# Splitting expert weights one piece at a time, with the low part written over the raw piece

### What is the reference?

```python
for t in range(S):
    y[:, :, t] = einsum('bhd,bhde->bhe', q[:, :, t], state)
    v_old = einsum('bhde,bhd->bhe', state, kt)
    state = state + bt * einsum('bhd,bhe->bhde', kt, vt - v_old)
...
x = ((x @ w_a) * (x @ w_b)) @ w_out
...
e_idx = argmax(x @ w_gate + modality_bias[modality_id], axis=1)
h = maximum(x[mask] @ w1[e], 0.0)
out[mask] = gate_w[mask, None] * (h @ w2[e])
```

### What does the change do?

Raw places go from three to four and high places from two to three; the low part has no places of its own and is written over the raw piece (four and three in the memory of seven). A load into a raw place therefore waits until the low store out of it has landed, and is issued one piece later in GpSimd's list. ScalarE's and VectorE's lists hold the pieces one at a time and not in pairs. VectorE's at_form (which frees the bank that the kq products write) moves ahead of sub_part 2, of a low piece and, after slot 1, of norm_root. The rest of the slot's lists is spread in the same manner.

```diff
-RAW_PLACES = 3
+RAW_PLACES = 4
+HI_PLACES = 3
...
         raw = rb.take(RAW_PLACES, SPLIT2)
-        s_raw_hi = rb.take(2, SPLIT2)
-        s_raw_lo = rb.take(2, SPLIT2)
-        s_hi = [s_raw_hi[:, i, :].bitcast(F32R) for i in range(2)]
-        s_lo = [s_raw_lo[:, i, :].bitcast(F32R) for i in range(2)]
+        s_raw_hi = rb.take(HI_PLACES, SPLIT2)
+        s_hi = [s_raw_hi[:, i, :].bitcast(F32R) for i in range(HI_PLACES)]
+        s_lo = [raw[:, i, :].bitcast(F32R) for i in range(RAW_PLACES)]
...
             def hi_expert(j):
                 act.wait_ge(s_raw[j % RAW_PLACES], 16 * (j // RAW_PLACES + 1))
-                if j >= 2:
-                    act.wait_ge(s_hs[j % 2], 16 * (j // 2))
-                copy(s_hi[j % 2], raw[:, j % RAW_PLACES, :]).then_inc(S["hi"], 1)
+                if j >= HI_PLACES:
+                    act.wait_ge(s_hs[j % HI_PLACES], 16 * (j // HI_PLACES))
+                copy(s_hi[j % HI_PLACES], raw[:, j % RAW_PLACES, :]).then_inc(S["hi"], 1)
...
-                hi_pieces(c, 0, 1)
+                hi_piece(c, 0)
                 a_copy(d, 0)
-                hi_pieces(c, 1, 2)
                 g_split(d, 0)
+                hi_piece(c, 1)
                 a_copy(d, 1)
-                hi_pieces(c, 2, 4)
                 g_split(d, 1)
+                hi_piece(c, 2)
                 if norm < GROUPS:
                     square(norm)
-                hi_pieces(c, 4, 6)
                 a_copy(d, 2)
+                hi_piece(c, 3)
...
             def lo_expert(j):
                 dve.wait_ge(S["hi"], ND + j + 1)
-                if j >= 2:
-                    dve.wait_ge(s_ls[j % 2], 16 * (j // 2))
-                dve.tensor_tensor(s_lo[j % 2], raw[:, j % RAW_PLACES, :], s_hi[j % 2].bitcast(F32), ALU.subtract
-                                  ).then_inc(S["lo"], 1)
+                dve.tensor_tensor(s_lo[j % RAW_PLACES], raw[:, j % RAW_PLACES, :],
+                                  s_hi[j % HI_PLACES].bitcast(F32), ALU.subtract).then_inc(S["lo"], 1)
...
-                lo_pieces(c, 0, 1)
+                lo_piece(c, 0)
                 sub_part(c, 0)
                 g_form(d, 0)
                 if c == 1:
                     lo_dense(6)
                 g_split(d, 0)
+                lo_piece(c, 1)
                 if run:
                     v_scale(c)
-                lo_pieces(c, 1, 2)
                 sub_part(c, 1)
                 g_form(d, 1)
-                lo_pieces(c, 2, 4)
                 if c == 1:
                     for i in range(7, 9):
                         lo_dense(i)
                 g_split(d, 1)
+                lo_piece(c, 2)
+                if c == 1:
+                    for i in range(9, 14):
+                        lo_dense(i)
                 if norm < GROUPS:
                     norm_sum(norm)
                     norm_guard(norm)
                 if c == 1:
-                    for i in range(9, 14):
-                        lo_dense(i)
-                sub_part(c, 2)
-                lo_pieces(c, 4, 6)
-                if norm < GROUPS:
                     norm_root(norm)
                 if c + 3 < PAIRS:
                     at_form(c + 3)
+                sub_part(c, 2)
+                lo_piece(c, 3)
+                if c > 1 and norm < GROUPS:
+                    norm_root(norm)
                 g_form(d, 2)
...
                 g_split(d, 2)
-                lo_pieces(c, 6, 8)
+                lo_piece(c, 4)
                 sub_part(c, 3)
                 if run:
                     r_sub(c)
                     kq_mask(c)
+                lo_piece(c, 5)
                 sub_part(c, 4)
...
             def load_expert_piece(j):
                 if j >= RAW_PLACES:
-                    pool.wait_ge(S["lo"], ND + j - RAW_PLACES + 1)
+                    pool.wait_ge(s_ls[j % RAW_PLACES], 16 * (j // RAW_PLACES))
                 pool.dma_start(raw[:, j % RAW_PLACES, :], we_in[j]).then_inc(s_raw[j % RAW_PLACES], 16)
...
-                pool.dma_start(ws_hi[e, c], s_hi[j % 2].bitcast(F32)).then_inc(s_hs[j % 2], 16)
-                pool.dma_start(ws_lo[e, c], s_lo[j % 2].bitcast(F32)).then_inc(s_ls[j % 2], 16)
+                pool.dma_start(ws_hi[e, c], s_hi[j % HI_PLACES].bitcast(F32)).then_inc(s_hs[j % HI_PLACES], 16)
+                pool.dma_start(ws_lo[e, c], s_lo[j % RAW_PLACES].bitcast(F32)).then_inc(s_ls[j % RAW_PLACES], 16)
...
                     store_expert_piece(j)
-                    if j + RAW_PLACES < MORE:
-                        load_expert_piece(j + RAW_PLACES)
+                    if 1 <= j and j - 1 + RAW_PLACES < MORE:
+                        load_expert_piece(j - 1 + RAW_PLACES)
 
             def slot(c):
-                expert_piece_moves(c, 0, 8)
+                expert_piece_moves(c, 0, 7)
                 if c % 2 == 0 and c // 2 + 1 < GROUPS:
                     triangle(c // 2 + 1)
-                expert_piece_moves(c, 8, 10)
+                expert_piece_moves(c, 7, 8)
                 if c + 1 < PAIRS:
                     load_row(c + 1)
-                expert_piece_moves(c, 10, 12)
+                expert_piece_moves(c, 8, 12)
```

More of the change, by code:

```diff
@@ L231, in build @@
         da0 db0 da1 db1 do0 do1 do2
-        lsb ost small wt0 wt1 wt2 wt3 wt4 wt5 wt6 wgm wgh wgl rch rexp rex rpe rtab grow tabmm raw0 raw1 raw2 hi lo wdone hs0 hs1 ls0 ls1 rord
+        lsb ost small wt0 wt1 wt2 wt3 wt4 wt5 wt6 wgm wgh wgl rch rexp rex rpe rtab grow tabmm raw0 raw1 raw2 raw3 hi lo wdone hs0 hs1 hs2 ls0 ls1 ls2 ls3 rord
         w1p0 w1p1 w1p2 w1p3 w2p0 w2p1 w2p2 w2p3 aside cx0 cx1 cxtr cxh cxl h1 hh hl omm osb gcur sc0 sc1 tabs pch"""
@@ L238, in build @@
         s_wt = [S[f"wt{i}"] for i in range(PARTS)]
-        s_raw = [S["raw0"], S["raw1"], S["raw2"]]
-        s_hs, s_ls = [S["hs0"], S["hs1"]], [S["ls0"], S["ls1"]]
+        s_raw = [S["raw0"], S["raw1"], S["raw2"], S["raw3"]]
+        s_hs, s_ls = [S["hs0"], S["hs1"], S["hs2"]], [S["ls0"], S["ls1"], S["ls2"], S["ls3"]]
         s_cx, s_sc = [S["cx0"], S["cx1"]], [S["sc0"], S["sc1"]]
@@ L860, in hi_expert, with hi_piece @@
                 act.wait_ge(s_raw[j % RAW_PLACES], 16 * (j // RAW_PLACES + 1))
-                if j >= 2:
-                    act.wait_ge(s_hs[j % 2], 16 * (j // 2))
-                copy(s_hi[j % 2], raw[:, j % RAW_PLACES, :]).then_inc(S["hi"], 1)
-            def hi_pieces(c, first, last):
-                for j in expert_pieces(c)[first:last]:
+                if j >= HI_PLACES:
+                    act.wait_ge(s_hs[j % HI_PLACES], 16 * (j // HI_PLACES))
+                copy(s_hi[j % HI_PLACES], raw[:, j % RAW_PLACES, :]).then_inc(S["hi"], 1)
+            def hi_piece(c, i):
+                for j in expert_pieces(c)[i:i + 1]:
                     hi_expert(j)
@@ L915, in slot @@
                 g_split(d, 2)
-                hi_pieces(c, 6, 8)
+                hi_piece(c, 4)
                 a_copy(d, 3)
+                hi_piece(c, 5)
                 if run:
@@ L920, in slot @@
                 g_split(d, 3)
-                hi_pieces(c, 8, 10)
+                hi_piece(c, 6)
+                hi_piece(c, 7)
                 a_copy(d, 4)
+                hi_piece(c, 8)
                 if run:
@@ L925, in slot @@
                 g_split(d, 4)
-                hi_pieces(c, 10, 12)
+                hi_piece(c, 9)
                 a_copy(d, 5)
+                hi_piece(c, 10)
                 g_split(d, 5)
+                hi_piece(c, 11)
                 if run:
@@ L1118, in lo_expert, with lo_piece @@
                 dve.wait_ge(S["hi"], ND + j + 1)
-                if j >= 2:
-                    dve.wait_ge(s_ls[j % 2], 16 * (j // 2))
-                dve.tensor_tensor(s_lo[j % 2], raw[:, j % RAW_PLACES, :], s_hi[j % 2].bitcast(F32), ALU.subtract
-                                  ).then_inc(S["lo"], 1)
-            def lo_pieces(c, first, last):
-                for j in expert_pieces(c)[first:last]:
+                dve.tensor_tensor(s_lo[j % RAW_PLACES], raw[:, j % RAW_PLACES, :],
+                                  s_hi[j % HI_PLACES].bitcast(F32), ALU.subtract).then_inc(S["lo"], 1)
+            def lo_piece(c, i):
+                for j in expert_pieces(c)[i:i + 1]:
                     lo_expert(j)
@@ L1222, in slot @@
                 g_split(d, 3)
+                lo_piece(c, 6)
                 if run:
@@ L1225, in slot @@
                 sub_part(c, 5)
-                lo_pieces(c, 8, 10)
+                lo_piece(c, 7)
                 if c + 1 < PAIRS:
                     s_add(c)
+                lo_piece(c, 8)
                 sub_part(c, 6)
@@ L1231, in slot @@
                 g_split(d, 4)
-                lo_pieces(c, 10, 12)
+                lo_piece(c, 9)
                 sub_part(c, 7)
+                lo_piece(c, 10)
                 g_form(d, 5)
                 g_split(d, 5)
+                lo_piece(c, 11)
                 if run:
@@ L1491, in _ @@
                 slot(c)
-            for r in range(2):
```

(6 more changed lines are left out.)

### What did one profiled run look like?

The page is one execution under the profiler, slowest core; times in us unless marked ns, Lnnn a source line. Parts: engine busy times, 40 slices in busy tenths (PEclk is TensorE's granted clock), DMA queues, the critical chain, the costliest instruction groups (busy, mean ns, idle before and its releaser), DMA issues.

```text
span 993.4 us, 28279 instructions
## 1 busy us (share of the span) xinstructions
PE 889.1 (90%) x12016; PEld 863.0 (87%) x12017; DVE 493.5 (50%) x984; ACT 268.2 (27%) x447; POOL 296.9 (30%) x553
## 2 busy tenths in 40 slices
PE   4568998989898998999998999999847999999996
PEld 4557997989898997989898998999847999999995
DVE  6959754665556754665556633343471121222211
ACT  3232132323322232322323232323301222222221
POOL 4000032433423342432434242434302223232231
PEclk9999899989999999999999998999957999999998
DMA  9973257676866578675976475445465101721141
GB/s 324 361 206 86 87 155 171 205 235 198 240 178 212 172 234 199 215 217 178 251 198 201 148 234 185 153 146 164 163 245 184 49 32 55 241 100 48 36 143 60
DMA packets 149723, 171.57 MB, mean 173 GB/s; under 512 B 100815, under 2 KB 118097, under 8 KB 148080
## 3 DMA queue, kind: packets, MB, share of 16 engines
q0 software_dynamic: 33232, 116.03, 34.8%
q1 hardware_dynamic: 116384, 53.97, 21.1%
HBM read 101.28 MB, written 69.07 MB: 171 GB/s over the span
## 4 chain that ended last, share of the span: by engine, by line
PE 57%; DVE 18%; DMA 13%; issue 6%; ACT 2%; POOL 2%; SPq 0%; DVEq 0%; ACTq 0%; POOLq 0%
DMA expert_split_scratch<-work 11%; PE pab L647 6%; PE pab L649 6%; PE pab L648 6%; PE pab L622 3%; PE pab L624 3%; PE pab L623 3%; DVE work L1068 3%; PE pto L622 3%; DVE work L1072 3%; PE pto L624 3%; PE pto L623 3%; DVE work L1121 2%; PE px L791 2%; PE pr L791 2%
## 5 line engine op out<-in xcount | busy, mean ns | idle before, releaser
L647 PE MATMUL pab<-x_hi,wbuf 128*128 128x256 f32 x864 | 257.4, 298 | 1.9 <-DVE x_lo L1130 1.9
L648 PE MATMUL pab<-x_hi,wbuf 128*128 128x256 f32 x864 | 250.6, 290 | 0.0
L649 PE MATMUL pab<-x_lo,wbuf 128*128 128x256 f32 x864 | 250.3, 290 | 0.0
L647 PEld LDWEIGHTS pab<-x_hi,wbuf 128*128 128x128 f32 x864 | 170.6, 197 | 6.4 <-DVE x_lo L1130 2.3
L648 PEld LDWEIGHTS pab<-x_hi,wbuf 128*128 128x128 f32 x864 | 171.3, 198 | 0.0
L649 PEld LDWEIGHTS pab<-x_lo,wbuf 128*128 128x128 f32 x864 | 171.1, 198 | 0.1
L1458 POOL DMA_DIRECT2D expert_split_scratch<-work x128 | 69.3, 542 | 331.8 <-DVE work L1121 323.9
L1121 DVE TENSOR_TENSOR work<-work 128x384 fp32r<-128x384 f32 x128 | 69.7, 554 | 83.9 <-DMA expert_split_scratch<-work 56.6
L622 PE MATMUL pto<-wbuf,g_hi 128*128 128x392 f32 x288 | 100.7, 350 | 2.7 <-DVE g_lo L1144 2.4
L624 PE MATMUL pto<-wbuf,g_lo 128*128 128x392 f32 x288 | 98.2, 341 | 1.1 <-issue 1.1
L623 PE MATMUL pto<-wbuf,g_hi 128*128 128x392 f32 x288 | 98.1, 341 | 0.0
(11 more groups left out here) (170 smaller groups left out, 1661.8 us busy)
## 6 DMA issues: line engine op xcount, KB each, us to landing
expert_split_scratch<-work POOLq DMA_DIRECT2D x256, 192.0 KB, 3.5
work<-we_in POOLq DMA_DIRECT2D x128, 192.0 KB, 4.2
work<-a_in POOLq DMA_DIRECT2D x12, 1792.0 KB, 9.9
wbuf<-expert_split_scratch SPq DMA_DIRECT2D x24, 384.0 KB, 6.6
wbuf<-expert_split_scratch SPq DMA_DIRECT2D x12, 768.0 KB, 9.6
work<-a_in SPq DMA_DIRECT2D x12, 512.0 KB, 5.6
inverse_in_scratch<-work SPq DMA_DIRECT2D x12, 512.0 KB, 6.3
work<-a_in SPq DMA_DIRECT2D x6, 768.0 KB, 6.7
```

The lines of the kernel that those rows point to most:

```text
L647: pe.matmul(to, w_hi, x_h, start=(k == 0), stop=False)
L648: pe.matmul(to, w_lo, x_h, start=False, stop=False)
L649: mm = pe.matmul(to, w_hi, x_l, start=False, stop=(k == KD - 1))
```

### How long did it take before?

| what | before |
| --- | --- |
| time, median of 3 runs | 989.53 us (987.9 to 997.37) |
| time of the profiled execution | 995.18 us |
| its span | 993.4 us |
| mean granted clock of TensorE | 0.952 |
| TensorE matmul busy | 889.1 us (90%) |
| TensorE idle from 120 to 680 us, summed over ten windows | 33.0 us of 560 |
| granted clock over the same windows, weighted by length | 0.96 |
| VectorE busy | 493.5 us (50%) |
| ScalarE busy | 268.2 us (27%) |
| expert stores, issue to landing | 3.5 us median, 256 of 192 KB |
| expert loads, issue to landing | 4.2 us median, 128 of 192 KB |

### Faster or slower?

Change in run time: -3.7%.

The time fell from a median of 992.5 us (four runs of the kernel before, taken beside it) to 956.12 us (954.92 to 961.51, four runs): a ratio of 0.9627, with a 95% interval of 0.9588 to 0.9665. The profiled executions have spans of 993.4 and 959.7 us.

The account below looks back on a forecast made before the run. The prediction took TensorE as the limit from 120 to 680 us. 14 us at the kq products, 5 at the first block and 6 of clock make 25; 989.5 - 25 = 965 us, range 947 to 984.

Parts of the forecast that it names:

- TensorE is the limit in the stage: From 120 to 680 us, TensorE bounds the kernel; at most 33 us of idle time and about 19 us of clock to win.
- The kq products' wait: TensorE's wait at the kq products (L543) behind VectorE's L1036: 14 of its 18.0 us would go.
- The wait before the first block: TensorE's wait at the first block (L572) behind r_sub (L1087): 5 of its 10.7 us would go.
- forecast sum of 19 us of idle time: TensorE's forecast idle gain: 14 us at the kq products and 5 us at the first block.
- The clock term: TensorE's granted clock, mean 0.96: 6 us would be given back by the calmer stage.
- forecast gain of 25 us: Whole forecast gain: 14 us at the kq products, 5 at the first block, 6 of the clock.
- A mechanism: In VectorE's list, L1036 goes ahead of low piece 3, sub_part 2 and mostly norm_root; no separate size given.
- the load's new wait: A load waits for the low store of four pieces before, which has 9 us or more against 3.5; should seldom show.
- The rival: GpSimd's stand at the triangle starves single pieces: 3 us lost in each of ten slots, ending at 995; slower by over 1%: 0.05.

### Why was the prediction right, and which steps were off?

The main cause of the measured outcome (956.12 us, a ratio of 0.9627): in the first stage, up to the last slot's transposes, the kernel before lost TensorE's time to VectorE being late in mid-slot. VectorE and ScalarE were held there by waits for the stores of expert pieces to land (104.2 us at ScalarE and 49.5 us at VectorE in the stage), and the change takes those waits off the lists that TensorE depends on. This takes both halves of the change together. The new places alone (four raw, three high, the low part over the raw piece) gave a ratio of 0.9873, the new lists alone (single pieces, with the old places) 0.9926, both 0.9627. The lists do away with the mid-slot waits: TensorE's waits for at_form and for r_sub, the two VectorE steps that release the kq products and the first block behind them, made 33.7 us before and 5.3 us in every kernel with the new lists. The places keep the waits from coming back at the slot's end, where the transposes wait for VectorE's last g_form: TensorE waited there 18.8 us with the old places, 17.3 us with one high place less, 30.9 us with one raw place less, and no time that the trace shows with four raw and three high.

- That TensorE is the limit in the stage, with idle time and clock to win: right. 20.9 us came from idle time and 13.1 us from the clock, 34.0 in all, and nothing came from anywhere else.
- The kq products' wait was to shrink by 14 us: it shrank by 17.7 (19.7 to 2.0). The wait before the first block was to shrink by 5: it lost 10.7 (14.0 to 3.3). What is left of both is slot 1's, where there are no pieces. Other small waits, 9.7 us new or grown, took much of the surplus back. That the forecast sum of 19 us of idle time came so near the 20.9 measured is therefore partly luck: both terms were too small, and nothing was reckoned for new waits.
- The clock term was the most mis-sized: 6 us were forecast, and the same matmuls took 13.1 us less. That is most of the difference between the forecast gain of 25 us and the 34.0 of the traces.
- A mechanism was wrong: part of the gain was put down to at_form going ahead of a low piece, sub_part 2 and mostly norm_root. With at_form alone put back in the kernel after the ratio stayed at 0.9637, and with at_form alone moved in the kernel before it became slower, 1.0065, since the wait passed to the first block (14.0 to 35.7 us).
- The prediction gave a low store 9 us or more to land, against 3.5 us to landing, so the load's new wait should seldom show. Both figures were off. In GpSimd's list the load stands behind the very next piece's stores, not two pieces on: from the issue of the low store to the point where GpSimd reached the load it was 4.9 us in the median of 114 loads up to 640 us, and 9 us or more for 4 of them. And the high and low stores just behind the 1792 KB row load took 7.9 to 10.7 us. GpSimd shows the wait 33 times, 75.0 us in all, and 44.7 us of it in 8 waits for the low store right behind the row load. It cost little (10.9 us of waits for raw pieces at ScalarE; TensorE's wait for x_lo, the tokens' low part, whose high part ScalarE makes behind the last piece, grew from 1.9 to 4.9 us). But the slow landings are the reason why neither place can be spared, which the prediction did not see.
- The rival, GpSimd's wait for the inverse's input (the triangle) starving the single pieces and costing 3 us in each of ten slots, did not come: that wait went from 52.9 us in 5 to 25.7 us in 4 of the stage, and ScalarE's waits for raw pieces make 10.9 us in all. The longest of these, 3.8 us until 392.0 us, does fall in a slot with such a stand (6.8 us until 375.9), and TensorE then waited 2.6 us for x_lo; no run separates this from the row load issued at 382.0 us.

Left open: no kernel was run with the row load moved or cut up. That it is what slows the transfers behind it is read from the landings: in the kernel after, in each of the nine slots from 172 us on, the first high store behind the row load landed 0.2 to 0.6 us after the row load itself, and of the 110 high stores issued elsewhere than in the 6 us behind a row load only one took more than 6 us. Which part of the new lists does away with the mid-slot waits is not separated either, beyond at_form: the single pieces in ScalarE's and VectorE's lists and the earlier place of the row load in GpSimd's were never run apart. And what a pause costs in clock differs: against the kernel after, the kernels with at least 14 us more idle time had 0.3 to 0.6 us more busy time for each microsecond of it, 13.1 for 20.9 in the kernel before and 10.6 for 29.8 with three raw places, each from one profiled execution.

### What carries over to other kernels?

- When an engine is late because waits for transfers stand in its list, moving one urgent instruction ahead of them can merely pass the wait to the next one: with VectorE's at_form alone moved, TensorE's wait was 18.0 us shorter at one product and 21.7 us longer at the next. Take the wait out, or give the transfer a place to wait in.
- Count the places of a ring by the slowest landing in the period, not by the median. Here that was up to 9 us behind a large load, three times the median of 3.0. With one place too few the change as a whole was worth 1% (one high place less) or nothing (one raw place less), with enough of them nearly 4%.
- Writing a result over its input merges two rings, and the place stays taken until the result has been stored. It paid here only with the memory of the low places put into one more raw and one more high place: with the low part over the raw piece in three raw places the ratio was 1.0013.

### What did the runs show of the hardware?

- A 192 KB store issued 1.1 us after a 1792 KB load in GpSimd's list landed 9.15 us later (median of such stores 3.0 us), in the kernel with the new lists and the old places. The same comes at nearly every slot's end: that kernel's chain has seven such landings between 7.09 and 9.15 us. The first store behind the row load landed half a microsecond after it, 0.50 to 0.55 us in each of nine slots. The Trainium skill's "DMA: Bandwidth & Descriptors", section "Two DMAs through the same engine are not ordered", says that descriptors of one queue start in order and overlap. The late landings behind the large load agree with a start in order, and are what it cost here.
- From the kernel before to the kernel after, 20.9 us less idle time, mostly in pauses of up to 4 us, came with 13.1 us less busy time for the same matmuls: an idle microsecond of TensorE cost some 1.6 us. With the waits at the slot's end in place of mid-slot it cost less, 1.3 to 1.6 us (10.6 us of busy time for 29.8 idle with one raw place less, 9.6 for 16.8 with one high place less).
